# Gate logits of two chunks moved from TensorE to VectorE

### What is the reference?

```python
# dense layer
h = x @ w_in                      # 512 -> 2048
r = np.maximum(h, 0.0)
x2 = (s * (r * r) + b) @ w_out    # 2048 -> 512
# routing, and one expert per token
logits = x2 @ w_gate              # (1536, 512) @ (512, 8)
expert_idx = np.argmax(logits, axis=1)
...
for e in range(E):                # E = 8
    xe = x2[expert_idx == e]
    out[expert_idx == e] = gate_w * (np.maximum(xe @ w1[e], 0.0) @ w2[e])
```

### Which lines change?

For the first two chunks the logits are computed by VectorE. At the start of the program a DMA writes the gate weights to DRAM turned, one row of 512 per expert. In the dense stage the SyncE queue loads such a row onto all 128 partitions, four buffers in turn, 16 loads in all; 11 of them stand between the loads and stores of the late w2 pieces and one after them. VectorE multiplies 128 tokens of x2 with one expert's row and sums along the row, two such operations at the end of each step. TensorE's transposes and logit matmuls remain for the last chunk alone. ScalarE writes a chunk of x2 over the one before when the last logit of that is done.

```diff
 (attention, SyncE, after the first loads)
             load_w(0, 0, 0, 1)
+            sp.dma_start(gate_rows, w_gate.rearrange("d e -> e d"), allow_slow_non_contiguous=True) \
+                .then_inc(gate_turned, 16)
             main_loop(sp, pair)
 (dense_mlp)
+        gate_at = x2_t
+        weighed = sbuf("weighed", [P, DM])
+        token_logits = sbuf("token_logits", [P, 4 * E])
...
+        GATE_LOADS = (5, 9, 13, 17, 21, 25, 29, 34, 38, 42, 46)
 (SyncE)
+            def load_gate(j):
+
+                if j == 0:
+                    sp.wait_ge(gate_turned, 16)
+                    sp.wait_ge(w_lo_done, NF - 2)
+                if j >= 4:
+                    sp.wait_ge(gated, 1 + 4 * (j - 3))
+                sp.dma_start(gate_at[:, j % 4, :], gate_rows[j % E].unsqueeze(0).partition_broadcast(P)) \
+                    .then_inc(gate_in[j % 4], 16)
+
+            for j in range(4):
+                load_gate(j)
             store(0)
...
                 if 2 <= m < LATE - 2:
                     load_w2(m + 2)
+                if m in GATE_LOADS:
+                    load_gate(GATE_LOADS.index(m) + 4)
                 if m == 35:
                     store(1)
+            load_gate(2 * E - 1)
             store(2)
 (ScalarE, outputs)
-                    act.wait_ge(x2_turned, 4 * c + 1)
+                    act.wait_ge(gated, 4 * E * c + 1)
 (VectorE)
+            def gate_tokens(c, o):
+
+                e, k = divmod(o, 4)
+                dve.wait_ge(x2_out, 4 * c + k + 1)
+                if o == 0 and later(c, 1):
+                    dve.wait_ge(logits_done, c)
+                dve.wait_ge(gate_in[e % 4], 32 * c + 16 * (e // 4) + 16)
+                dve.wait_ge(gated, 4 * E * c + o + 1)
+                dve.tensor_tensor_reduce(weighed[:], x2[:, k, :], gate_at[:, e % 4, :], 1.0, 0.0, ALU.mult, ALU.add,
+                                         token_logits[:, E * k + e:E * k + e + 1]).then_inc(gated, 1)
+                if o == 4 * E - 1:
...
+                    dve.tensor_copy(out, token_logits[:]).then_inc(logits_done, 1)
...
-                    if later(c, 1) and 1 <= f <= 6:
-                        gate_step(c - 1, f - 1)
+                    if later(c, 1):
+                        gate_tokens(c - 1, 2 * f)
+                        gate_tokens(c - 1, 2 * f + 1)
                 activation_rest(c, NF - 1)
 
             all_chunks(dve, chunk)
             for f in range(6):
-                gate_step(NC - 1, f)
+                last_gate_step(f)
 (TensorE)
                     down(c, f)
-                    if later(c, 1) and f < 5:
-                        gate_step(c - 1, f)
 
             all_chunks(pe, chunk)
             for f in range(5):
-                gate_step(NC - 1, f)
+                last_gate_step(f)
```

More of the change, by code:

```diff
@@ L35, in two, with attention @@
     return x.rearrange("p (a c) -> p a c", a=2)
-def attention(nc, consts, q, k, v, centroids, w1, w2, w_split, stage, w_parts, staged, w_in_out, xT):
+def attention(nc, consts, q, k, v, centroids, w1, w2, w_split, stage, w_parts, staged, w_in_out, xT, w_gate, gate_rows,
+              gate_turned):
     ctx = ExitStack()
@@ L719, in dense_mlp @@
 def dense_mlp(nc, consts, tables, made, ring, w2, w_split, w_loaded, x2_stored, stage, w_parts, staged, w_in_out, xT,
-              s, b, w_gate, x2_dram, logits):
+              s, b, w_gate, gate_rows, gate_turned, x2_dram, logits):
     identity, ones = consts
@@ L763, in dense_mlp @@
          act_lo_done, x2_summed, x2_out, x2_turned, turned_copied,
-         logits_ready, logits_done, relued, w2_hi_done, w2_lo_done) = [sem(x) for x in (
+         logits_ready, logits_done, gated, relued, w2_hi_done, w2_lo_done) = [sem(x) for x in (
              "consts_in", "w_hi_done", "w_lo_done", "x_hi_done", "x_lo_done", "h_ready", "squared",
              "act_done", "act_hi_done", "act_lo_done", "x2_summed", "x2_out", "x2_turned",
-             "turned_copied", "logits_ready2", "logits_done", "relued", "w2_hi_done", "w2_lo_done")]
+             "turned_copied", "logits_ready2", "logits_done", "gated", "relued", "w2_hi_done", "w2_lo_done")]
         w2_in = [sem(f"w2_in{x}") for x in range(4)]
+        gate_in = [sem(f"gate_in{x}") for x in range(4)]
         hi_stored = [sem(f"hi_stored{x}") for x in range(4)]
@@ L915, in activation_rest, with last_gate_step @@
                     .then_inc(act_lo_done, 1)
-            def gate_step(c, f):
+            def gate_tokens(c, o):
[8 more added lines that the diff above has]
+                if o == 4 * E - 1:
+                    dve.wait_ge(gated, 4 * E * c + 4 * E + 1)
+                    out = logits[:, 4 * c:4 * c + 4, :].rearrange("p a e -> p (a e)") if isinstance(c, int)                         else logits[:].rearrange("p a e -> p (a e)")[:, bass.ds(4 * E * c, 4 * E)]
+                    dve.tensor_copy(out, token_logits[:]).then_inc(logits_done, 1)
+            def last_gate_step(f):
+                c = NC - 1
                 if f < 4:
-                    dve.wait_ge(x2_turned, 4 * c + f + 2)
+                    dve.wait_ge(x2_turned, f + 1)
                     dve.tensor_copy(x2_t[:, :, P * f:P * f + P], turn_ps[:]).then_inc(turned_copied, 1)
                 if f == 5:
[L923 to L926, removed]
+                    dve.wait_ge(logits_ready, 1)
+                    dve.tensor_copy(logits[:, 4 * c:4 * c + 4, :].rearrange("p a e -> p (a e)"), logit_ps[:, 0:4 * E])
+            dve.sem_inc(gated, 1)
             x_rest(0)
@@ L983, in down, with last_gate_step @@
                 op.then_inc(x2_summed, 1)
-            def gate_step(c, f):
+            def last_gate_step(f):
                 if f < 4:
-                    pe.wait_ge(x2_out, 4 * c + f + 1)
+                    pe.wait_ge(x2_out, 4 * (NC - 1) + f + 1)
                 if 0 < f < 5:
-                    pe.wait_ge(turned_copied, 4 * c + f)
-                if f == 0 and later(c, 1):
-                    pe.wait_ge(logits_done, c)
+                    pe.wait_ge(turned_copied, f)
                 if f < 4:
@@ L1004, in gate_step @@
                         op.then_inc(logits_ready, 1)
-            pe.sem_inc(x2_turned, 1)
             def chunk(c):
@@ L1451, in clustered_attention_and_experts @@
     x2_dram = nc.dram_tensor("x2_rows", [N + 1, DM], F32, kind="Internal").ap()
+    gate_rows = nc.dram_tensor("gate_rows", [E, DM], F32, kind="Internal").ap()
     w_split = nc.dram_tensor("w_split", [E, 2, P, SLOT], F32, kind="Internal").ap()
@@ L1462, in clustered_attention_and_experts @@
         made = ctx.enter_context(nc.semaphore("consts_made"))
+        gate_turned = ctx.enter_context(nc.semaphore("gate_turned"))
         w_loaded = [ctx.enter_context(nc.semaphore(f"w_loaded{x}")) for x in range(2)]
@@ L1478, in clustered_attention_and_experts @@
             w_parts = [both.enter_context(nc.sbuf_tensor(f"w_parts{x}", [P, 2, PIECE], F32R)) for x in range(2)]
-            attention(nc, consts, q, k, v, centroids, w1, w2, w_split, stage, w_parts, staged, (w_in, w_out), xT)
+            attention(nc, consts, q, k, v, centroids, w1, w2, w_split, stage, w_parts, staged, (w_in, w_out), xT,
+                      w_gate, gate_rows, gate_turned)
             ring = ctx.enter_context(nc.sbuf_tensor("ring", [P, 4 * SLOT], F32R, side="right"))
             dense_mlp(nc, consts, tables, made, ring, w2, w_split, w_loaded, x2_stored, stage, w_parts, staged,
-                      (w_in, w_out), xT, s, b, w_gate, x2_dram[1:N + 1, :], logits)
+                      (w_in, w_out), xT, s, b, w_gate, gate_rows, gate_turned, x2_dram[1:N + 1, :], logits)
         experts(nc, consts, tables, ring, w_split, w_loaded, x2_stored, logits, x2_dram, out)
```

### What does the profiler show before the change?

The page is one execution under the profiler, slowest core; times in us unless marked ns, Lnnn a source line. Parts: engine busy times, 40 slices in busy tenths (PEclk is TensorE's granted clock), DMA queues, the critical chain, the costliest instruction groups (busy, mean ns, idle before and its releaser), DMA issues. The chain is left out here.

```text
span 869.3 us, 13167 instructions
## 1 busy us (share of the span) xinstructions
PE 788.7 (91%) x3962; PEld 603.6 (69%) x3963; DVE 417.6 (48%) x728; ACT 358.2 (41%) x616; POOL 341.7 (39%) x369
## 2 busy tenths in 40 slices
PE   4599998999989975999999999999859979999995
PEld 3566565666656634888788878888748757787774
DVE  4667787777877645554534453433342111121120
ACT  4566767667666734443422223222103212223221
POOL 5446647575574643000166666650044000000043
PEclk9599999999999997999999999999859999999998
DMA  8319586695854783330276768878776999500992
GB/s 195 146 47 329 186 274 230 212 311 211 288 204 177 291 290 106 114 97 25 97 262 222 248 235 273 280 243 363 265 280 172 426 433 431 216 0 0 430 402 85
DMA packets 79211, 197.71 MB, mean 227 GB/s; under 512 B 31551, under 2 KB 41791, under 8 KB 72002
## 3 DMA queue, kind: packets, MB, share of 16 engines
q1 hardware_dynamic: 73986, 121.71, 41.9%
q0 software_dynamic: 5184, 75.50, 22.0%
HBM read 123.78 MB, written 74.45 MB: 228 GB/s over the span
## 5 line engine op out<-in xcount | busy, mean ns | idle before, releaser
L359 ACT ACTIVATE probs<-probs,low 128x768 f32<-128x768 f32 x96 | 90.0, 937 | 72.0 <-DVE probs L484 71.4
L633 PEld LDWEIGHTS probs_turned_ps<-identity,probs 128*128 128x128 f32 x576 | 66.1, 142 | 76.3 <-issue 29.3
L969 PE MATMUL h_ps<-x_hi,ring 128*128 128x512 f32 x336 | 113.1, 397 | 0.0
L633 PE MATMUL probs_turned_ps<-identity,probs 128*128 128x128 f32 x576 | 100.5, 285 | 13.1 <-DVE probs_t L491 8.6
L484 DVE TENSOR_SCALAR_CACHE_REDUCE probs<-work_ps 128x768 f32<-128x768 f32 x96 | 91.3, 951 | 43.0 <-PE work_ps L568 41.1
L887 ACT ACTIVATE act_f<-act_f,scale_bias 128x512 f32<-128x512 f32 x48 | 39.2, 817 | 171.7 <-DVE act_f L941 171.6
L568 PE MATMUL work_ps<-k,q 128*128 128x384 f32 (+1 forms) x384 | 95.3, 374 | 10.8 <-DVE q L446 6.2
L298 POOL TENSOR_TENSOR w_parts<-w_raw,w_parts 128x1024 fp32r<-128x1024 f32 x42 | 99.6, 2371 | 7.7 <-POOL w_parts L295 7.7
L1336 DVE TENSOR_TENSOR in_place<-ht_ps,h_hi 128x512 fp32r<-128x512 f32 x32 | 22.1, 692 | 152.0 <-ACT h_hi L1223 152.0
L1405 PE MATMUL h_ps<-ring,xg_hi 128*128 x256 | 85.1, 414 | 6.3 <-DMA ring<-w_split 3.7
L792 POOL CAST ring<-attn_t 128x512 fp32r<-128x512 f32 x48 | 32.8, 683 | 144.3 <-DMA attn_t<-in_moe_w_dram 144.2
(11 more groups left out here) (190 smaller groups left out, 1310.9 us busy)
## 6 DMA issues: line engine op xcount, KB each, us to landing
ring<-w_split POOLq DMA_DIRECT2D x16, 4096.0 KB, 18.8
w_split<-w_parts SPq DMA_DIRECT2D x40, 1024.0 KB, 5.3
w_raw<-in_moe_w_dram SPq DMA_DIRECT2D x40, 512.0 KB, 6.2
attn_t<-in_moe_w_dram SPq DMA_DIRECT2D x48, 256.0 KB, 3.1
w_split<-ring SPq DMA_DIRECT2D x48, 256.0 KB, 2.1
w_split<-attn_t SPq DMA_DIRECT2D x48, 256.0 KB, 2.5
w_raw<-in_moe_w_in_dram SPq DMA_DIRECT2D x16, 256.0 KB, 2.7
w_raw<-in_moe_w_out_dram SPq DMA_DIRECT2D x16, 256.0 KB, 3.1
```

Source lines behind the costliest of these rows:

```text
L359: act.activation(probs[e][:, t, :], probs[e][:, t, :], ACT.Exp, bias=low[e][:, t:t + 1], scale=-1.0, accum_out=sums[e][:, t:t + 1]).then_i ...
L633: op = pe.transpose(pt[c][:, P * t:P * t + P], probs[e][:, 3 * c + t, P * block_no:P * block_no + P], identity[:])
L969: op = pe.matmul(h_ps[f % 2][:], weights(f, z)[:, 0, cols], x[:, a, :], start=a == 0 and (z, x) == (0, x_hi), stop=a == KD - 1 and z == 1)
```

### How fast was the old version?

| what | value |
|---|---|
| device time, median of 3 (lowest to highest) | 872.93 us (869.79 to 872.97) |
| time of the profiled execution | 871.1 us |
| its span | 869.3 us |
| TensorE matmul busy in the span | 788.7 us (91%) |
| VectorE busy in the span | 417.6 us (48%) |
| mean DMA throughput | 227 GB/s |

### What did the forecast say?

The prediction took TensorE to bound the dense stage: 10 us of gate work off its path, less about 1.5 us for late gate loads, gave 864.5 us as likeliest, range 860 to 873.

### What happened to the run time?

About level: a run takes 0.42% more time than it did.

The kernel got slightly slower: 874.76 us (median of 20 runs, 872.39 to 883.84) against 872.82 us for the kernel before (20 runs, 869.32 to 874.24). The ratio is 1.0042, 95% interval 1.0023 to 1.0061. I had forecast 864.5 us. The profiled span is 873.1 us against 869.3 us.

The account below looks back on a forecast made before the run.

Parts of the forecast that it names:

- TensorE is the bound of the dense stage, and two chunks' gate turns are worth 10 us there: Dense stage, second and third chunk: TensorE has no gaps; four gate turns of 1.25 us per chunk, 10 us in all.
- VectorE's added work is not in the way: Dense stage: two added operations cost 1.5 us on top of about 2.1 in a 5.5 us step, no stall expected.
- Each gate load delays the queue of w2 pieces by about 1 us, so the gain loses about 1.5 us: Dense stage's DMA queue: the load behind piece 46 lands near 591, VectorE wants it near 588, TensorE bears some 5 us.
- The experts' weights then come some 10 us later, still ahead of their use: Weight loads for the experts' stage: some 10 us later, yet landing before the experts use them.
- The way to a slower kernel: Dense stage: gate loads cost the w2 queue 3 us or more each, VectorE waits; about 878 us; chance of slower 0.16.

### Why was the prediction wrong?

The main cause: what TensorE gained was given back at the end of the dense stage's block, where every engine waits for GpSimd's drain (the last instruction that it executes in the block), and that drain lasts until the third 4 MB load of the experts' weights has landed. The dense matmuls end 8.8 us earlier, but the drain ends at 628.0 us instead of 624.7. VectorE, done at 618, stands 10.21 us. With that one load moved behind the boundary, the routing started at 617.7 us instead of 628.3. This alone did not make the kernel faster than the one before (871.57 against 871.95 us), since the moved load then stands ahead of the experts' first gathered tokens, for which TensorE waited 7.89 us. With the load moved in both kernels, the change was worth 6.8 us (878.33 to 871.57 us); with the load where it was, it cost 1.9 us.

- **TensorE is the bound of the dense stage, and two chunks' gate turns are worth 10 us there: right.** The output copy of the last chunk came 8.8 us earlier, and 12.0 us earlier (616.18 to 604.16) when the late gate loads were left out, somewhat more than the sum. (That kernel has the rows of four experts alone and routes tokens otherwise, so it is read only up to the end of the dense stage.)
- **VectorE's added work is not in the way: right, but mis-sized.** I took 0.75 us for one of the 64 operations, from a 0.68 us operation of the same shape. Their mean was 0.97 us. TensorE's waits for VectorE in the stage sum to 1.5 us.
- **Each gate load delays the queue of w2 pieces by about 1 us, so the gain loses about 1.5 us: the delay was taken too large, the loss too small.** The last piece came 6.5 us later. Ten gate loads stand ahead of it among the pieces, so that is some 0.65 us each. Leaving the late loads out took back 6.1 us of it with VectorE's operations in place, so the loads cause it. The DMA of the change alone, in the kernel before, gave only 2.2 us; but the same code placed the last piece 2.4 to 3.3 us apart in two profiles, so whether the lateness is really larger together with the faster chunks stays open. VectorE waited 9.8 us in all for three late rows. The last chunk's output copy came 3.2 us later than without those loads (607.38 against 604.16), of which the profile lists 1.5 us as TensorE's waits for VectorE.
- **"The experts' weights then come some 10 us later, still ahead of their use": the step that failed.** It asked only when TensorE needs the weights. Nothing computes with the third load at 628 us. But the block's end waits for its landing all the same, and the kernel before had half a microsecond of slack there: GpSimd's drain ended at 624.7 us, VectorE's at 625.2. Any gain in the dense stage beyond that half microsecond had to bring the landing of the loads forward too. The third load is released by TensorE and can move with it: without the late gate loads it was issued at 598.9 us instead of 611.0, and the boundary opened at 620.2 instead of 625.4. The change started the first load 7 us later, and the third, issued at 605.3, landed behind the other two.
- **The way to a slower kernel: right in where it begins, wrong in how it costs.** It had the late rows stop VectorE, with TensorE behind it, and the third chunk and the weights slip by 15 us, to 878 us. The queue was late, by 7 us at the first ring load, but the third chunk ended 8.8 us earlier; the time went at the boundary.

Even without the late gate loads, the full gain was out of reach: the three ring loads could not start before the pieces ended at 585 us, took 34.6 us, and held the boundary until 620. What remains open is 1.1 us in the experts' stage, which may be scatter, and why the last chunk's gate took 1.6 us longer (607.38 to 617.86 against 616.18 to 625.02). After the dense matmuls ended, TensorE's granted clock fell, to 0.83 in the mean of 604 to 614 us and to 0.50, the lower of its two levels, in 614 to 620. The kernel before, whose dense matmuls ran until 616 us, had 1.00 in both stretches; no run isolates that.

### What carries over to other kernels?

Before crediting a stage with a gain, look at its end: list what every engine does at the boundary, and how much slack each has. The gain beyond the smallest slack comes only if the change moves that engine's work forward too. A prefetch that nobody needs yet still counts if an engine has to drain it before the boundary opens. Small loads put into the queue of a late chain of loads and stores are paid by what starts when that chain ends.

### What did the runs show of the hardware?

- **GpSimd's drain at a block's end lasts as long as its own DMA.** It took 13.7 us before, 22.7 after and 21.0 without the late gate loads. With the third load moved away, in the changed kernel, it took 22.8 us where the later of the two loads left took 22.3 us from issue to landing; in the kernel before, 15.9 us and 15.8. It took 0.1 us on SyncE, which had DMA in flight as well (four stores of x2 issued from 608.00 us, which took 14.5 to 20.0 us to land, drain at 609.9). The Trainium skill, VectorE: DVE Perf Modes, section The DRAIN you can't avoid, tells of drains from the start and end of a program that take about 12 ns on all engines. The drains here stand between two blocks within the program and took 122 ns and more, so that figure does not carry over to them.
- **VectorE and GpSimd slow each other when both read SBUF.** While GpSimd split w2 pieces (431 to 584 us), the median of VectorE's multiply-and-sum operations was 974 ns, up to 1786; after it had finished, the eight that were left took 683 to 696 ns. The tile view of the two stretches (min/median/max):

```profile
L948 DVE CUSTOM_DVE_ANT_0 weighed<-attn_t,w_raw x56: 676/974/1786, 431.1 to 582.8; 128x512 f32<-128x512 f32 x56
...
L948 DVE CUSTOM_DVE_ANT_0 weighed<-attn_t,w_raw x8: 683/692/696, 589.9 to 602.0; 128x512 f32<-128x512 f32 x8
```

  By the timelines of both engines, the 24 of the 64 operations that overlapped no operation of GpSimd took 0.70 us at most, while the 40 others took 1.07 us in the median and up to 1.79. GpSimd's subtraction of a piece rose from 1351 to 1468 ns in the mean; with the gate loads alone in the kernel before it was 1345, with VectorE's operations alone 1404. The Trainium skill, SBUF — State Buffer, section SBUF: two separate sides, says that a VectorE operation with two SBUF inputs and a GpSimd operation reading SBUF take a shared pair of ports in turn, each for its whole length; these times agree with it.
- **A turned copy of 16 KB in pieces of four bytes kept the DMA busy and moved almost nothing.** In the second slice of the page after (21.8 to 43.7 us) the rate was 2 GB/s; from 15 to 45 us the DMA share was 0.84 at 15 GB/s, against 0.47 at 148 GB/s before. With the change's DMA alone, in the kernel before, it was 0.83 at 17 GB/s, and with VectorE's operations alone 0.46 at 145. It cost nothing visible here: the dense stage's first matmul started at 335.0 us, 335.4 before.
